# Experts' first product with the weight blocks standing and the turned rows streaming, 128 columns a product

## The edit

The first product changes its operands' places: a 128x128 block of w1 stands in the array and the 128 turned rows of the tile stream. The result has features on the partitions and rows on the free axis, which is the layout that the second product needs. The ReLU moves into the high part's copy, and VectorE's subtraction applies it as well. The transposes of `turn`, the buffer `hid` and two semaphores go. The accumulators are doubled: two banks for each parity of the tile.

```diff
-        psU = [ps[:, i, :] for i in range(2)]
-        psHT = [ps[:, 2 + i, :] for i in range(2)]
+        psHT = [[ps[:, 2 * p + i, :] for i in range(2)] for p in range(2)]
...
-            def relu(j):
+            def hidden(j, par, first=False):
+                if not first:
+                    act.wait_ge(s_yp, j)
                 for i in range(2):
                     act.wait_ge(s_up, 2 * j + (i + 1))
-                    act.activation(hid[:, i], psU[i], ACT.Relu).then_inc(s_hid, 1)
-
-            def hidden(j):
-                for i in range(2):
-                    act.wait_ge(s_ht, 2 * j + (i + 1))
-                    act.copy(hh[:, i].rearrange("p c t -> p (c t)"), psHT[i]).then_inc(s_hh, 1)
+                    act.activation(hh[:, i].rearrange("p c t -> p (c t)"), psHT[par][i], ACT.Relu).then_inc(s_hh, 1)
...
             def tile(j, par, free):
 
                 weights(j + 1, 1 - par, W1C)
-                relu(j)
                 rows(j + 1, 1 - par)
                 weights(j, par, W2C)
+                hidden(j, par)
                 result(j - 1, 1 - par, free)
-                hidden(j)
...
-            def hidden(j):
+            def hidden(j, par):
                 for i in range(2):
                     dve.wait_ge(s_hh, 2 * j + (i + 1))
-                    dve.tensor_tensor(hl[:, i].rearrange("p c t -> p (c t)"), psHT[i],
-                                      hh[:, i].rearrange("p c t -> p (c t)").bitcast(F32), ALU.subtract).then_inc(s_hl, 1)
+                    dve.scalar_tensor_tensor(out=hl[:, i].rearrange("p c t -> p (c t)"), in0=psHT[par][i], scalar=0.0,
+                                             in1=hh[:, i].rearrange("p c t -> p (c t)").bitcast(F32), op0=ALU.max,
+                                             op1=ALU.subtract).then_inc(s_hl, 1)
...
-            def up(j, par, first=False):
+            def up(j, par, early=False):
 
                 pe.wait_ge(s_xl, j + 1)
-                pe.wait_ge(s_wl, CD if first else w1_split(j))
+                pe.wait_ge(s_wl, CD if early and not par else w1_split(j))
+                if not early:
+                    pe.wait_ge(s_hl, 2 * j - 2)
                 for i in range(2):
-                    fs = slice(i * HF, (i + 1) * HF)
-                    for c in range(CD):
-                        pe.matmul(psU[i], xh[:, par, c], w1h[:, par, c, fs], start=(c == 0), stop=False)
-                        pe.matmul(psU[i], xh[:, par, c], w1l[:, par, c, fs], start=False, stop=False)
-                        m = pe.matmul(psU[i], xl[:, par, c], w1h[:, par, c, fs], start=False, stop=(c == CD - 1))
+                    for f in range(HC):
+                        o = psHT[par][i][:, f * P:(f + 1) * P]
+                        fs = slice((i * HC + f) * P, (i * HC + f + 1) * P)
+                        for c in range(CD):
+                            pe.matmul(o, w1h[:, par, c, fs], xh[:, par, c], start=(c == 0), stop=False)
+                            pe.matmul(o, w1h[:, par, c, fs], xl[:, par, c], start=False, stop=False)
+                            m = pe.matmul(o, w1l[:, par, c, fs], xh[:, par, c], start=False, stop=(c == CD - 1))
                     m.then_inc(s_up, 1)
-
-            def turn(j):
-                for i in range(2):
-                    pe.wait_ge(s_hid, 2 * j + (i + 1))
-                    for c in range(HC):
-                        t = pe.transpose(psHT[i][:, c * P:(c + 1) * P], hid[:, i, c * P:(c + 1) * P], ident[:])
-                    t.then_inc(s_ht, 1)
...
-            up(0, 0, first=True)
+            up(0, 0, early=True)
             rows(1, 1, 16)
-            turn(0)
-            with pe.Fori(0, TURNS) as m:
+            for j in range(1, UN + 1):
+                up(j, j % 2, early=j == 1)
+                rows(j + 1, 1 - j % 2, 16 * ((j + 1) // 2 + 1))
+                down(j - 1, 1 - j % 2)
+            with pe.Fori(1, TURNS) as m:
                 for i in range(UN):
                     j, par, n16 = m * UN + (i + 1), (i + 1) % 2, m * (8 * UN) + (16 * (i // 2) + 32)
                     up(j, par)
                     rows(j + 1, 1 - par, n16)
                     down(j - 1, 1 - par)
-                    turn(j)
             up(NT - 2, 1)
             rows(NT - 1, 0, 16 * ((NT + 1) // 2))
             down(NT - 3, 0)
-            turn(NT - 2)
             up(NT - 1, 0)
             down(NT - 2, 1)
-            turn(NT - 1)
             down(NT - 1, 0, last=True)
```

More of the change, by code:

```diff
@@ L1218, in experts @@
         xl = sb("xl", [P, 2, CD, P], F32R)
-        hid = sb("hid", [P, 2, HF])
         hh = sb("hh", [P, 2, HC, P], F32R)
@@ L1229, in experts @@
         s_up = sem("s_up")
-        s_hid = sem("s_hid")
-        s_ht = sem("s_ht")
         s_hh = sem("s_hh")
@@ L1344, in tile @@
                 weights(j + 1, 1 - par, W1C)
-                relu(j)
                 rows(j + 1, 1 - par)
                 weights(j, par, W2C)
+                hidden(j, par)
                 result(j - 1, 1 - par, free)
-                hidden(j)
             rows(0, 0)
             weights(1, 1, W1C)
-            relu(0)
+            hidden(0, 0, first=True)
             rows(1, 1)
             weights(0, 0, W2C)
-            hidden(0)
             for j in range(1, UN + 1):
@@ L1362, in _ @@
             tile(NT - 2, 1, 16 * ((NT - 3) // 2))
-            relu(NT - 1)
             weights(NT - 1, 0, W2C)
+            hidden(NT - 1, 0)
             result(NT - 2, 1, 16 * ((NT - 3) // 2))
-            hidden(NT - 1)
             result(NT - 1, 0, 16 * ((NT - 1) // 2))
@@ L1381, in weights @@
                     dve.tensor_tensor(lo(par), raw, hi(par).bitcast(F32), ALU.subtract).then_inc(s_wl, 1)
-            def hidden(j):
+            def hidden(j, par):
                 for i in range(2):
                     dve.wait_ge(s_hh, 2 * j + (i + 1))
-                    dve.tensor_tensor(hl[:, i].rearrange("p c t -> p (c t)"), psHT[i],
-                                      hh[:, i].rearrange("p c t -> p (c t)").bitcast(F32), ALU.subtract).then_inc(s_hl, 1)
+                    dve.scalar_tensor_tensor(out=hl[:, i].rearrange("p c t -> p (c t)"), in0=psHT[par][i], scalar=0.0,
+                                             in1=hh[:, i].rearrange("p c t -> p (c t)").bitcast(F32), op0=ALU.max,
+                                             op1=ALU.subtract).then_inc(s_hl, 1)
             rows(0, 0)
             weights(CD, 1, W1C)
+            hidden(0, 0)
             rows(1, 1)
             weights(2 * CD, 0, W2C)
-            hidden(0)
             def tile(j, par):
```

## What the kernel has to compute

```python
# x (2, 768, 384), w1 (8, 384, 1024), w2 (8, 1024, 384), float32
e = ...                                   # expert of this token
h = np.maximum(x[b, s] @ w1[e], 0.0)
out[b, s] = p[e] * (h @ w2[e])
```

## Where the time went without the edit

| | |
|---|---|
| time, median of 2 runs | 616.64 us (615.24 to 618.04) |
| span of the profiled execution | 613.7 us |
| mean granted TensorE clock over the span | 0.797 |
| PE busy | 503.6 us (82%) in 7052 products |
| DVE busy | 369.3 us (60%) |
| ACT busy | 286.3 us (47%) |
| experts' tiles | from about 300 us to about 475 us |

### One profiled run, no edit

One profiled execution on the slowest core, in us unless ns is written; L12 is line 12 of the kernel. 1 busy time (PEld: TensorE's weight loads), 2 busy tenths in 40 slices (PEclk: granted clock), 3 DMA queues, 4 the chain that ended last, 5 costly groups with the idle time before them and its releaser, 6 DMA issues.

```text
span 613.7 us, 16957 instructions
## 1 busy us (share of the span) xinstructions
PE 503.6 (82%) x7052; PEld 461.3 (75%) x7052; DVE 369.3 (60%) x540; ACT 286.3 (47%) x463; POOL 97.9 (16%) x132
## 2 busy tenths in 40 slices
PE   6728789798979897202999999999998796799997
PEld 5628678687868786102889989899897585799997
DVE  4593356424460112741799999999993437777671
ACT  4304223131313223322799999999983134343532
POOL 4322231030500000282011010110100600000000
PEclk9776565557557675555999999999999699799999
DMA  7744510101000002355376555674100410000202
GB/s 130 132 79 99 202 30 3 22 10 29 4 3 4 4 3 74 138 200 190 119 257 241 197 180 181 227 245 140 51 17 23 133 36 0 0 1 2 77 1 79
DMA packets 60835, 54.66 MB, mean 89 GB/s; under 512 B 41156, under 2 KB 54340, under 8 KB 60775
## 3 DMA queue, kind: packets, MB, share of 16 engines
q1 hardware_dynamic: 55750, 41.37, 22.7%
q0 software_dynamic: 3968, 12.19, 5.9%
q10 hardware_dynamic: 1056, 0.20, 0.2%
HBM read 76.16 MB, written 12.19 MB: 144 GB/s over the span
## 4 chain that ended last, share of the span: by engine, by line
PE 45%; DVE 3%; ACT 2%; issue 2%; DMA 1%; POOL 0%; DVEq 0%; POOLq 0%
PE ps L1423 4%; PE ps L1425 4%; PE ps L1424 4%; PE ps L1440 4%; PE ps L1442 4%; PE ps L1441 4%; PE ps L1704 3%; PE ps L1702 3%; PE ps L1703 3%; PE ps L1689 3%; PE ps L1691 2%; PE ps L1690 2%; PE ps L1432 2%; PE ps L1413 1%; DVE cv L1629 1%
## 5 line engine op out<-in xcount | busy, mean ns | idle before, releaser
L1381 DVE TENSOR_TENSOR w2l<-raw,w2h 128x768 fp32r<-128x768 f32 x76 | 67.8, 952 | 6.9 <-ACT w2h L1324 6.8
L1381 DVE TENSOR_TENSOR w1l<-raw,w1h 128x1024 fp32r<-128x1024 f32 x54 | 62.9, 1219 | 3.3 <-ACT w1h L1324 1.2
L1324 ACT CAST w2h<-raw 128x768 fp32r<-128x768 f32 x76 | 58.3, 852 | 1.2 <-DMA raw<-in_moe_w_dram 1.2
L1440 PE MATMUL ps<-w2h,hh 128*128 128x384 f32 x152 | 52.3, 344 | 1.8 <-DVE hl L1386 1.8
L1324 ACT CAST w1h<-raw 128x1024 fp32r<-128x1024 f32 x54 | 53.4, 1069 | 0.7 <-DMA raw<-in_moe_w_dram 0.7
L1442 PE MATMUL ps<-w2h,hl 128*128 128x384 f32 x152 | 50.9, 335 | 0.0
L1441 PE MATMUL ps<-w2l,hh 128*128 128x384 f32 x152 | 50.8, 334 | 0.0
L1423 PE MATMUL ps<-w1h,xh 128*128 128x512 f32 x114 | 47.6, 417 | 1.6 <-DVE xl L1373 1.6
L1425 PE MATMUL ps<-w1h,xl 128*128 128x512 f32 x114 | 45.8, 401 | 0.0
L1424 PE MATMUL ps<-w1l,xh 128*128 128x512 f32 x114 | 45.3, 397 | 0.0
L1689 PE MATMUL ps<-mh,wih 128*128 128x384 f32 x96 | 33.8, 352 | 10.3 <-ACT h L1560 10.3
(11 more groups left out here) (215 smaller groups left out, 1187.8 us busy)
## 6 DMA issues: line engine op xcount, KB each, us to landing
raw<-in_moe_w_dram SPq DMA_DIRECT2D x57, 512.0 KB
raw<-in_moe_w_dram SPq DMA_DIRECT2D x76, 384.0 KB
x_sorted<-zeros SPq DMA_DIRECT2D x1, 3648.0 KB, 13.2
x_all<-x_sorted POOLq DMA_DIRECT2D x19, 192.0 KB, 2.8
y_sorted<-x_all POOLq DMA_DIRECT2D x19, 192.0 KB, 2.2
q_nat<-in_q_dram SPq DMA_DIRECT2D x24, 96.0 KB, 3.1
v_nat<-in_v_dram SPq DMA_DIRECT2D x24, 96.0 KB, 3.0
out_dram<-res SPq DMA_DIRECT2D x12, 192.0 KB, 2.0
```

Source lines behind the costliest of these rows:

```text
L1324: act.copy(hi(par), raw).then_inc(s_wh, 1)
L1381: dve.tensor_tensor(lo(par), raw, hi(par).bitcast(F32), ALU.subtract).then_inc(s_wl, 1)
L1440: pe.matmul(psY[par], hh[:, i, c], w2h[:, par, f], start=(f == 0), stop=False)
```

## Forecast, written ahead of the run

TensorE (PE) was taken to pace 19 row tiles: 72 products at 7.9 to 8.6 us replace about 5.0 us, adding 2.9 to 3.6 us a tile, 55 to 69 us in all. Forecast 678 us, range 655 to 842 us.

## On the chip

Slower: a run takes 12.6% more time than it did.

The changed kernel takes 698.16 us (median of 2 runs, 697.69 to 698.64), where 616.64 us stood before: 12.6% slower, ratio 1.1256 with a 95% interval from 1.1139 to 1.1372. Its profiled execution spans 696.1 us at a mean granted clock of 0.787; PE is busy for 582.6 us (84%) in 7926 products, DVE for 370.1 us and ACT for 267.3 us.

The account below looks back on a forecast made before the run.

Parts of the forecast that it names:

- the load's price: First product: each of 72 narrow products costs 0.109 to 0.12 us, 7.9 to 8.6 us a tile.
- the turning's 0.87 us: First product: the eight transposes of a tile go, counted within the about 5.0 us that the change rewrites.
- ScalarE's saved pass: Tile pipeline: ScalarE loses its separate ReLU pass but waits for PE, so the saving is worth nothing.
- the full clock's pace: First product: 0.109 to 0.12 us a product applied to all 19 tiles, with no clock term.
- the 61 us forecast: Whole kernel: the loss implied by predicting 678 us where 616.64 us stood before.
- dearer case: First product: rounded type falls to plain f32's 0.24 us, 12 us more a tile, near 840 us; 3 chances in 10.
- main case: First product: 72 narrow products add 2.9 to 3.6 us a tile on PE, 55 to 69 us over 19 tiles.
- cheap case: First product: loads hide fully, products keep 4.1 us, 0.87 us of transposes goes per tile; about 600 us; no separate chance.

## Looking back

### Why the kernel became slower, and where the prediction was right and wrong

**The cause.** The change cuts the first product from 18 products of 512 streamed columns a tile into 72 of 128, and each has to load 128 columns of weights into the array. With 128 columns streaming, that load is longer than the stream and sets the pace: 0.111 us a product, 8.0 us a tile where 4.1 us stood. PE paces the tiles before and after, so it all reaches the end: with the 0.87 us of transposes saved, 3.02 us a tile, 57 us of the 74 us by which the kernels differ side by side. Another 15 us come from PE's clock, which stayed at half speed longer at the experts' start. Four kernels fix the first part. Cutting the old form to 128 columns, with the rows still standing and the transposes kept, gave the same pace of 0.11 us and cost 79.6 us by itself: 74 us of slower tiles and 6 us of clock. In the changed kernel, half the standing columns brought a product from 0.111 to 0.06 us; half the streamed columns left it at 0.11 us. The old form in pieces of 256 columns, at 0.12 us a product, lost only 3 to 5 us. The Trainium skill, "TensorE: Matmul & The Clock Gate", section "LDWEIGHTS (loading the stationary operand)", gives a load as its columns over 1.2, in ns: 107 ns for 128 and 53 for 64. The measured 0.111 and 0.06 us lie 4 and 7 ns above it.

**The size.** The prediction took the load's price from the old transposes, 0.109 us each, and from identity products that start every 0.12 us. It came to 2.9 to 3.6 us a tile and 55 to 69 us in all. Measured: a tile went from 9.50 to 12.52 us, 3.02 us, which is 57 us over 19 tiles. That step held. So did the step that the turning's 0.87 us is gained: the version that cut the width and kept the turning took 13.38 us a tile, 0.86 us more than the changed kernel. And so did the step that ScalarE's saved pass is worth nothing: with the pass put back the changed kernel took 693.3 us, and without it 694.1 us in the same batch.

**What was missed.** The prediction's sum had no term for the clock; it took every product at the full clock's pace. That is the step that failed: of the 20 us between the 61 us forecast and the 81.5 us measured, 15 are there, and about 8 are the drift of the first measurement told below, less 4 us by which the tiles came out cheaper. The stated range of 655 to 842 us holds 698.2 us by luck as much as by its reasons: its upper end came from a dearer case that didn't happen, while the terms of the main case alone, 55 to 69 us, end at 686 us, and even the 74 us of the comparison side by side lies above them. In the kernel before, PE went from 1.2 to 2.4 GHz 5.5 us after the experts' first product; after the change it took 35.8 us, with PE at work for all but 1.2 us of it. Half of each stretch is lost, 2.8 and 17.9 us, so the change pays 15 us more. The chain showed the narrow products at 0.21 us in that stretch, and the rise came during the first second product, of 384 columns. With the clock raised ahead of the experts by products on the identity matrix, whose results nobody uses, it fell back 11 us after the first narrow product, 1.3 us behind a wait of 1.5 us for tile 1's rows, and the kernel still took 689.1 us. With 16 such products also between the narrow first products of tiles 0 and 1, it stayed full and the time fell to 679.8 us, 14.4 us below the changed kernel beside it. In the later tiles every narrow first product is followed by a second one of 384 columns, and there the clock holds at 2.4 GHz until PE waits for 2.0 us ahead of the last tile's second product.

What exactly kept the clock low stays open. Narrow streams alone don't: the old form cut to 128 columns has them too, and there the clock rose after 18 us, right behind the transposes that the change removes, with no product of 384 columns before. Its mean granted clock was 0.799 to 0.807 in four runs, that of the changed kernel 0.774 to 0.792 in six. With half the standing columns, and so shorter loads behind the same 128 streamed, it rose after 5.4 us. Nor is it the wait that the transposes used to cover, 1.2 us in the changed kernel between the first products of tiles 0 and 1, by itself: with half the standing columns PE waited 1.5 us there and the clock held. Load-paced products and that wait together would fit the runs with 128 streamed columns, and in the changed kernel the clock rose 18 us behind the wait; but no run removes the wait alone, so this isn't shown. So of the 15 us about 6 come with the width, and the rest only when the transposes between the first two narrow products go as well.

**The books.** From the first rows' turning to the last second product's final step the profile has 187.9 us before (286.1 to 474.0) and 261.2 us after (294.6 to 555.8): 73.3 us. 57.4 us of tiles and 15.1 us of clock make 72.5 us. From the same mark to the end of the program two profiles of either kernel give 327.6 and 327.5 us before, 401.5 and 401.7 after: 74.0 us. Timed again side by side, the kernels also differed by 74.0 us (694.13 against 620.13). The first measurement's 81.5 us holds some 8 us more, by medians of two runs each. Its profiles show as much ahead of the experts, in code that the change leaves alone, where two profiles of the kernel before differ by 6.8 us. What moves that earlier stage from run to run stays open; the clock is a candidate, since from 200 to 230 us it stood at 0.70 in the profile of the kernel before that reached the experts at 286.1 us, and at 0.50 in the one that reached them at 292.9.

**The alternatives.** The dearer case, in which the rounded type falls to plain f32's pace of 0.24 us on a narrow stream (3 chances in 10, about 840 us), did not happen: 128 columns took 0.111 us and 64 the same. The cheap case, with loads that hide fully and about 600 us, did not happen either. It would need the loads halved: with 64 standing columns the kernel took 603.3 us in one run, but it leaves out half the hidden features.

No version that computes the whole result beats the kernel before. The best with the weights standing, 679.8 us, is still 9.6% slower, or 60 us, and 57 of them are the 3 us a tile.

### What to carry to other kernels

Before turning a product around to save transposes, count weight loads: in this kernel a load of 128 columns takes 0.11 us at 2.4 GHz. Products of 64 and 128 streamed columns were paced by it, those of 256 hardly, and no width between was run. The eight transposes saved (0.87 us a tile) were bought with 3.9 us of loads. PE that is nearly 100% busy isn't PE at its best: after such a change look at the granted clock at the start of the stage, above all where products paced by their loads follow each other, with a wait between them that the work taken out used to cover. And compare a stage between its own marks before believing a difference of whole times, since an untouched stage moved by up to 8 us here.

### What the runs showed of the hardware

- With the rounded type, a product takes 0.11 us at 64 and 128 streamed columns, 0.12 at 256, 0.17 at 384 and 0.23 at 512, all with 128 standing columns at 2.4 GHz; with 64 standing and 128 streaming it takes 0.06 us. The distance behaves like the longer of load and stream; at 128 columns, where both were run, it is the same whichever operand stands.
- Streaming less made the kernel slower: with 64 of 128 rows streaming, the granted clock went up and down between its two levels through all the experts (0.84, 0.59 and 0.75 in three stretches of 10 us with PE busy throughout), although a second product of 384 columns follows each narrow one, and the time rose to 780 us in one run.
- A PE at work on narrow products stayed at 1.2 GHz for 18 us without a gap, and for 35.8 us with one gap of 1.2 us; what the engine did before each rise is seen in the runs (products of 384 columns, or eight transposes after 18 us of narrow products), but how the chip weighs them isn't. With 64 standing columns in place of 128 the same narrow stream had the full clock after 5.4 us.
